# Attention interleaved with the MLP, MLP weights streamed, units of 384 tokens, a tick's scores in front of the MLP's half chunk

## The chip, the cores and the metric

One core of a Trainium2 chip. The metric is the device time of one execution in microseconds. Three runs of the kernel before took 727.87, 728.6 and 730.4 us, so the median is 728.6. TensorE (PE) does the matmuls, VectorE (DVE), ScalarE (ACT) and GpSimd (POOL) the rest, and SyncE (SP) issues all DMAs. Each engine works through its own list in order and waits on semaphores.

## What is computed

Three layers, all in float32:

```python
# q, k, v: 4 batches x 8 heads x 576 x 64; blocks of 64: query block i sees key blocks j <= i
attn = softmax(q @ k.T / 8, masked) @ v          # -> x: 2304 tokens x 512
h = x @ w_in                                     # 512 -> 2048
g = where(h >= 1, h, where(h <= -1, 0, (h + 1) ** 2 / 4))
y = g @ w_out                                    # 2048 -> 512
logits = y @ phi                                 # 32 slots, 4 for each of 8 experts
d = softmax over tokens(logits); slot_in = d.T @ y
slot_out = relu(slot_in @ w1[e]) @ w2[e]         # 512 -> 1024 -> 512
out = softmax over slots(logits) @ slot_out
```

## The kernel before

**Precision.** Scores and the MLP are computed with each operand split in a high part (float32r) and the rest. A product of the MLP is three matmuls: high by high, high by rest, rest by high. The scores put high parts and rests side by side on the 128 rows, so two matmuls do (L420, L422).

**Attention.** The 32 heads go as 16 pairs. A pair is six steps (`BINS`, L157): each scores one or two query tiles (`scores`, L402), VectorE takes the maxima (L865), ScalarE the exponentials (L702), GpSimd normalises (L1115), TensorE turns the probabilities (L436), ScalarE copies them out of PSUM (L714), and TensorE multiplies by v (`times_v`, L439, L456). Turning lags 11 steps behind the scores, the product with v 17. For each head VectorE splits q and k (L849, L850, L855) and GpSimd the rest of k (L1109); SP loads the raw heads (L296) and copies the high part of q to the second half (L310); the scores of the head wait for that copy.

**MLP.** All 16 chunks of 128 hidden columns of both weight matrices lie split in SBUF: 3 are loaded during attention, 13 when its buffers come free (`load_w`, L313). The raw weights are split by ScalarE (high part, L744) and VectorE (rest, L892). The tokens go in 8 units of 288. A step is one chunk of one unit: `first` (12 matmuls of 128x288, x by w_in, L493 to L495), the gate on ScalarE (L750) and VectorE (L922, L927), its split (L757 on ScalarE, L931 on VectorE), and two steps later `second` (12 matmuls of 128x288, w_out as the weights, L512 to L514) into banks 0 to 3. The hidden values of even and odd steps have a bank each (4 and 5). The first 16 or so MLP steps carry what is left of attention between their matmuls (`drain_of`, L184).

**Side work.** During the next unit TensorE turns y (L553), computes its logits with phi (L529, L537), turns the exponentials (L560) and adds d.T @ y (L568).

**Tail.** Behind the last unit come its own side work, the experts' two layers (L581, L611) and the output (L690). The weights of the experts are 16 tiles of 2 MB. Ten places hold the first ten; SP fills them from the last two units on, each when the MLP is done with what lay there (`load_expert`, L344). The other six go in quarters to places that layer 1 has read (L363).

The loops that order TensorE's work:

```python
for step in range(STEPS):
    attention_step(step)
for i in range(MLP_STEPS + LAG):
    ...
    if i < MLP_STEPS:
        first(i)
    if before is not None:
        attention_step(before)
    if i >= LAG:
        second(i - LAG)
    if behind is not None:
        attention_step(behind)
```

Of the kernel before, what the change touches and what calls it, by code (L numbers as in the profile page):

```python
# [11 lines left out]
P = 128  # L12
# [10 lines left out]
def build(nc, qk, v_main, v_tail, w_mlp, phi, w1, w2, out):  # L23
# [11 lines left out]
    U = S // 2  # L35
    UNITS = TOKENS // U
    TT = U // 3
    NT = 3 * UNITS
# [3 lines left out]
    EFC = EF // P  # L42
    pe, act, dve, pool, sp = nc.tensor, nc.scalar, nc.vector, nc.gpsimd, nc.sync

    with ExitStack() as ctx:
# [18 lines left out]
        l_tok = place("l_tok", [TT, NT, SLOTS])  # L64
        d_tok = place("d_tok", [TT, 3, SLOTS])
        slot_acc = place("slot_acc", [TT, DM])
        part = place("part", [P, U])
        exp_all = place("exp_all", [P, U])
        small = place("small", [P, 64])
        XH_AT = at[0]  # L70
        x_hi = place("x_hi", [P, 2, DC, U], F32R)
# [6 lines left out]
        YT_AT = at[0]  # L78
        y_t = place("y_t", [P, DC, U])
        masks = place("masks", [P, two_s + 64], F32, YT_AT)  # L80
        YTOK_AT = at[0]
        y_tok = place("y_tok", [TT, 3, DM])
        at[0] += 512
        X_AT = at[0]
        x = place("x", [P, UNITS, DC, U])
        x_lo = place("x_lo", [P, UNITS, DC, U], F32R, X_AT)
        W_AT = at[0]
        W_STEP = 8192
        w_raw, w_lo, w_hi = [], [], []
        for f in range(FF):  # L90
            w_raw.append(place(f"w_raw{f}", [P, 2, DM], F32, W_AT + f * W_STEP))
            w_lo.append(place(f"w_lo{f}", [P, 2, DM], F32R, W_AT + f * W_STEP))
            w_hi.append(place(f"w_hi{f}", [P, 2, DM], F32R, W_AT + f * W_STEP + W_STEP // 2))
        assert W_AT + FF * W_STEP <= SBUF_TOP


        EARLY = 3
        N_PROB, N_QK = 3, 4
# [3 lines left out]
        HEAD_W = 1280  # L102
        P_OFF = [0, 128, 384, 768]
        at[0] = XH_AT
        qk_raw = [place(f"qk_raw{i}", [P, QK_W]) for i in range(2)]
        assert at[0] <= G_AT + 512
        at[0] = YT_AT + 4 * QK_W
        v_sb = [place(f"v_sb{i}", [P, KB, 2, D]) for i in range(2)]
        stats = place("stats", [P, 2, 9])
        rsum = place("rsum", [P, N_PROB, 9])  # L110
        inv = place("inv", [P, N_PROB, 9])
        assert at[0] <= X_AT
        at[0] = W_AT + EARLY * W_STEP
        qk_1 = [place(f"qk_1{i}", [P, QK_W], F32R) for i in range(N_QK)]
        qk_2 = [place(f"qk_2{i}", [P, QK_W], F32R) for i in range(N_QK)]
        prob = [None] * N_PROB
        for p in range(pairs - N_PROB, pairs):
            prob[p % N_PROB] = place(f"prob{p % N_PROB}", [P, 2 * HEAD_W + S])
        prob_t = [place(f"prob_t{i}", [P, 2 * HEAD_W + KB * P]) for i in range(2)]
        assert at[0] <= W_AT + FF * W_STEP  # L120


        tile_at = [X_AT - 512, X_AT - 512 + 16384] + [W_AT + 2 * k * W_STEP for k in range(8)]
# [9 lines left out]

        W2_EARLY = {}
        for k, (e, q) in enumerate([(2, 0), (3, 0), (2, 1)]):
            offset = (XH_AT, XH_AT + 4096, tile_at[1] + 16384)[k]
            W2_EARLY[e, q] = place(f"w2_early{k}", [P, 2, DM], F32, offset)
        h_sb = [place(f"h_sb{g}", [P, EF], F32, G_AT + 4096 * g) for g in range(2)]
        y2_sb = [place(f"y2_sb{g}", [P, DM], F32, YT_AT + 2048 * g) for g in range(2)]
        so_r = place("so_r", [P, DM], F32R, YTOK_AT)  # L140
        slot_in = place("slot_in", [TT, DM], F32, YTOK_AT + 2048)
        st_sb = place("st_sb", [P, DC, SLOTS], F32, YTOK_AT + 4096)
        rs = place("rs", [TT, 2, NT], F32, YTOK_AT + 4608)
        c_at = tile_at[6]
        c4 = place("c4", [TT, NT, 4, SLOTS], F32, c_at)
# [9 lines left out]
        T4_LOW = BANK - 2 * P  # L155
        T4_AT = 3 * BANK - T4_LOW
        BINS = [[(0, 3, 0)], [(1, 3, BANK)], [(0, 1, 2 * BANK), (None, 4, T4_AT)],  # L157
                [(0, 2, 0), (0, 0, 384)], [(1, 2, BANK), (1, 0, BANK + 384)], [(1, 1, 2 * BANK)]]
        NB = len(BINS)
        NSTAT = sum(len(items) for items in BINS)  # L160
        STAT = {item[:2]: n for n, item in enumerate(item for items in BINS for item in items)}
        keys_of = lambda t: P * (t + 1) if t < 4 else S
        prob_at = lambda hd, t: 2 * HEAD_W if t == 4 else HEAD_W * hd + P_OFF[t]
        BLOCKS = [(hd, t, kb) for hd in range(2) for kb in range(4) for t in range(kb, 4)]
        T_COL = {(hd, kb): P * BLOCKS.index((hd, kb, kb)) for hd in range(2) for kb in range(4)}
        BLOCKS += [(None, 4, kb) for kb in range(KB)]
        N_FILL = -(-len(BLOCKS) // 4)
        Q_CUT = 2 * P
        RANGES = [(0, Q_CUT, 7, 0), (Q_CUT, T4, 7, 0), (T4, S, 7, T4 - Q_CUT)]
        PV = [[(0, 0)], [(0, 1)], [(1, 0)], [(1, 1), (1, 2)], [(1, 3), (2, 0), (2, 1)], [(2, 2), (2, 3), (2, 4)]]  # L170
        NORMALISE_AT = {0: [(0, 3), (0, 2), (0, 0), (0, 1)], 3: [(1, 3), (1, 2), (1, 0), (1, 1), (None, 4)]}


        T_LAG = 2 * NB - 1
        V_LAG = T_LAG + NB
        STEPS = NB * pairs
        DRAIN_TO = STEPS + V_LAG + 2
        PHI_FROM = 30
        W_EVERY, W_LOAD_AT, W_SPLIT_AT = 30, 5, 17
        LAG = 2  # L180
        AHEAD = 5
        MLP_STEPS = UNITS * FF

        def drain_of(i):  # L184

            if i == 0:
                return None, None
# [1021 lines left out]
```

## Time and profile before

| | |
|---|---|
| median of three runs | 728.6 us (727.87 to 730.4) |
| the profiled execution | 729.39 us, span 728.2 us, mean granted clock 0.97 |
| TensorE | 681.6 us busy, 94% of the span, 5134 matmuls |
| weight loads of TensorE | 582.8 us busy |
| VectorE, ScalarE, GpSimd | 416.5, 316.6 and 155.7 us busy |
| chain that ended last | TensorE 79%, DMA 8%, VectorE 6% |
| DMA | 77.48 MB, mean 106 GB/s |

The profile is of one execution. The span runs from its first instruction to its last; the execution's own time is 1.2 us longer. Durations of matmuls are longer than the distance between their starts, since they overlap in the array; the distance of starts is what a matmul costs in a gapless stretch. "Idle before" names what ended the wait in front of an instruction. PEclk is the granted clock of TensorE: 1.00 is 2.4 GHz, 0.50 is 1.2 GHz, and a number between is a mix of the two over the stretch.

### The profile page before, as it was taken

Reading aid. Unit: us, or ns where it says so; the run is one execution under the profiler, and the core shown is the slowest. Engines: PE = TensorE matmul, PEld = TensorE weight load, DVE = VectorE, ACT = ScalarE, POOL = GpSimd, SP = SyncE. Lnnn points to the kernel's source line nnn. Section 1 sums busy time; section 2 is a strip of 40 time slices with the busy share of each in tenths; the row PEclk is TensorE's granted clock in tenths of the full one; section 3 lists DMA queues with packets and bytes.
Section 4 is the critical chain, followed back from the end, with each engine's and each line's share of the span. In section 5 each row is a group of like instructions: output and inputs, shape, how many; then the busy total and the mean of one; then the engine's idle time right before and its main releaser. Section 6 shows DMA issues by size and latency. Waiting matters only on the chain.

```text
span 728.2 us, 13436 instructions
## 1 busy us (share of the span) xinstructions
PE 681.6 (94%) x5134; PEld 582.8 (80%) x5134; DVE 416.5 (57%) x862; ACT 316.6 (43%) x762; POOL 155.7 (21%) x221
## 2 busy tenths in 40 slices
PE   3599999999989999999999999999999999997976
PEld 2476776676778999999999999999999999993322
DVE  5888989989555664445445455445445445444314
ACT  4567767777654443333323333333333333322102
POOL 4688878768470000000000000000000000000000
PEclk9699999999999999999999999999999999997995
DMA  7748766785242200000000000000000017787966
GB/s 182 198 110 199 186 162 162 182 189 127 74 165 85 105 1 2 1 1 1 1 1 1 1 1 1 1 1 2 1 1 1 1 40 302 275 314 313 326 281 259
DMA packets 21696, 77.48 MB, mean 106 GB/s; under 512 B 3712, under 2 KB 4736, under 8 KB 20352
## 3 DMA queue, kind: packets, MB, share of 16 engines
q1 hardware_dynamic: 21632, 76.62, 34.1%
q8 instruction: 41, 0.67, 0.4%
q14 instruction: 23, 0.19, 0.1%
HBM read 66.65 MB, written 4.72 MB: 98 GB/s over the span
## 4 chain that ended last, share of the span: by engine, by line
PE 79%; DMA 8%; DVE 6%; issue 2%; ACT 2%; SPq 2%; DVEq 0%; ACTq 0%
PE banks L493 10%; PE banks L512 9%; PE banks L495 9%; PE banks L494 9%; PE banks L514 9%; PE banks L513 9%; PE banks L456 5%; PE banks L420 4%; DMA qk<-qk 4%; PE banks L436 4%; PE banks L422 3%; PE banks L581 2%; DMA w_sb<-w 2%; DVE stats L865 2%; DMA qk_raw<-qk 1%
## 5 line engine op out<-in xcount | busy, mean ns | idle before, releaser
L493 PE MATMUL banks<-x_hi,w_hi 128*128 128x288 f32 x512 | 155.2, 303 | 0.5 <-DVE w_lo L892 0.4
L512 PE MATMUL banks<-g_hi,w_hi 128*128 128x288 f32 x512 | 152.4, 298 | 0.0
L514 PE MATMUL banks<-g_hi,w_lo 128*128 128x288 f32 x512 | 151.2, 295 | 0.0
L494 PE MATMUL banks<-x_lo,w_hi 128*128 128x288 f32 x512 | 151.1, 295 | 0.0
L495 PE MATMUL banks<-x_hi,w_lo 128*128 128x288 f32 x512 | 150.8, 295 | 0.0
L513 PE MATMUL banks<-g_lo,w_hi 128*128 128x288 f32 x512 | 150.5, 294 | 0.0
L922 DVE SCALAR_TENSOR_TENSOR g_a<-g_a 128x288 f32<-128x288 f32 x128 | 58.7, 459 | 145.3 <-ACT g_a L750 144.8
L750 ACT ACTIVATE g_a<-banks,small 128x288 f32<-128x288 f32 x128 | 64.0, 500 | 144.1 <-PE banks L495 144.1
L757 ACT ACTIVATE g_hi<-g_full 128x288 fp32r<-128x288 f32 x128 | 56.8, 444 | 121.9 <-DVE g_full L927 121.9
L493 PEld LDWEIGHTS banks<-x_hi,w_hi 128*128 128x128 f32 x512 | 96.1, 188 | 13.0 <-issue 11.6
L1115 POOL TENSOR_SCALAR prob<-prob,inv 128x512 f32<-128x512 f32 (+2 forms) x144 | 98.5, 701 | 34.7 <-DVE inv L875 32.3
L931 DVE TENSOR_TENSOR g_lo<-g_full,g_hi 128x288 fp32r<-128x288 f32 x128 | 59.0, 461 | 70.2 <-ACT g_hi L757 70.2
L512 PEld LDWEIGHTS banks<-g_hi,w_hi 128*128 128x128 f32 x512 | 96.4, 188 | 1.6 <-issue 1.5
L513 PEld LDWEIGHTS banks<-g_lo,w_hi 128*128 128x128 f32 x512 | 96.3, 188 | 0.0
L495 PEld LDWEIGHTS banks<-x_hi,w_lo 128*128 128x128 f32 x512 | 96.2, 188 | 0.0
L494 PEld LDWEIGHTS banks<-x_lo,w_hi 128*128 128x128 f32 x512 | 96.2, 188 | 0.0
L514 PEld LDWEIGHTS banks<-g_hi,w_lo 128*128 128x128 f32 x512 | 96.1, 188 | 0.0
L702 ACT ACTIVATE prob<-banks,stats 128x512 f32<-128x512 f32 (+2 forms) x144 | 78.3, 548 | 38.5 <-DVE stats L865 37.4
L420 PE MATMUL banks<-qk 128*128 128x512 f32 (+2 forms) x192 | 70.4, 377 | 24.0 <-DMA qk<-qk 13.9
L420 PEld LDWEIGHTS banks<-qk 128*128 128x128 f32 x192 | 39.3, 205 | 46.7 <-DMA qk<-qk 22.6
L865 DVE TENSOR_REDUCE stats<-banks 128x1 f32<-128x512 f32 (+2 forms) x144 | 68.7, 514 | 8.2 <-PE banks L422 6.5
L714 ACT ACTIVATE prob_t<-banks 128x512 f32<-128x512 f32 (+1 forms) x112 | 59.7, 548 | 31.0 <-PE banks L436 30.7
(112 smaller groups left out, 831.9 us busy)
## 6 DMA issues: line engine op xcount, KB each, us to landing
w_sb<-w SPq DMA_DIRECT2D x10, 2048.0 KB, 8.4
qk_raw<-qk SPq DMA_DIRECT2D x64, 304.0 KB, 4.6
w_sb<-w SPq DMA_DIRECT2D x21, 512.0 KB, 10.4
w_raw<-w_mlp SPq DMA_DIRECT2D x16, 512.0 KB, 5.2
qk<-qk SPq DMA_DIRECT2D x32, 160.0 KB, 4.2
out<-o_sb SPq DMA_DIRECT2D x18, 256.0 KB, 3.1
v_sb<-v_main SPq DMA_DIRECT2D x16, 256.0 KB, 4.6
w_early<-w SPq DMA_DIRECT2D x3, 512.0 KB, 12.7
```

The costliest lines, as they stand in the source:

```text
L420: pe.matmul(flat[:, c + k0:c + k1], one[:, P * t:P * t + P], one[:, K_AT + k0:K_AT + k1], start=(h == of[0]), stop=False)
L493: pe.matmul(o, wh, xh, start=(c == 0), stop=False)
L494: pe.matmul(o, wh, xl, start=False, stop=False)
L495: mm = pe.matmul(o, wl, xh, start=False, stop=(c == DC - 1))
L512: pe.matmul(o, wh, gh, start=(f == 0), stop=False)
L513: pe.matmul(o, wh, gl, start=False, stop=False)
L514: mm = pe.matmul(o, wl, gh, start=False, stop=(f == FF - 1))
L702: act.activation(prob[b][:, o:o + keys_of(t)], flat[:, at_:at_ + keys_of(t)], ACT.Exp, bias=stats[:, p % 2, c:c + 1], scale=1.0, accum_out ...
L714: act.activation(prob_t[p % 2][0:rows, BANK * i:BANK * i + width], bank[0:rows, b, 0:width], ACT.Copy).then_inc(s_pt, 1)
L750: act.activation(g_a[:, i % 2, :], bank[:, 4 + i % 2, 0:U], ACT.Relu, bias=half, scale=0.5).then_inc(s_ga, 1)
L865: dve.tensor_reduce(stats[:, p % 2, c:c + 1], flat[:, at_:at_ + keys_of(t)], AX.X, ALU.max, negate=True).then_inc(s_max, 1)
L1115: pool.tensor_scalar(v, v, inv[:, b, c:c + 1], 1.0, ALU.mult, ALU.mult).then_inc(s_norm, 1)
```

## The change

Nearly everything between the loads and the tail is ordered anew. Time is cut into ticks. In an even tick from `M0` = 14 on TensorE does the `first` of one step, in an odd one the `second` of an earlier step.

- **Phases.** A pair of heads is three phases instead of six steps: tiles 2 and 0 of both heads, tile 1 of both with the common tile 4, tile 3 of both. Twelve phases (the first batch) run in 14 ticks without MLP. The next twelve are spread over ticks 12 to 43, three in 7 ticks, and the last 24 from tick 72 to 138, three in 8. Scores of a phase stand at its tick `SC`, turning 3 ticks later (2 in the prologue), the product with v another 2 (1) later.
- **Order in a tick.** TensorE: scores, then the half chunk, then turning, product with v, side work. ScalarE: gate or split of g, copies of turned blocks, exponentials, copy of x, split of a raw weight chunk. VectorE: maxima, gate or split of g, inverses, split of x, splits of heads.
- **Units of 384 tokens.** Six instead of eight. `first` has 12 matmuls of 128x384; `second` takes g as the weights and w_out as the moving operand: 9 matmuls of 128x512, which give y with tokens on the rows. y is turned afterwards for the logits (it was turned for the slots before).
- **PSUM.** Banks 0 and 1 hold scores, 2 and 3 in turn everything else of attention and side work (2 to 5 and 6, 7 too in the prologue), 4 to 6 y, and 7 alone the hidden values: `first` waits for the gate's ScalarE half of the step before.
- **Weights.** Chunks 0, 4, 8 and 12 stay in SBUF (`HOME`). The other twelve (`STREAM`) pass through a ring of four slots. In unit 0 the raw chunk is loaded, split by ScalarE (now all high parts) and GpSimd (the rest, VectorE before), and both halves are written to a scratch tensor in HBM; units 1 to 5 load the two halves (1 MB a chunk) from there.
- **x.** It is split straight from PSUM, ScalarE the high part, VectorE the rest, into a ring of three units.
- **Gate.** Both VectorE operations read SBUF alone (one read PSUM before).
- **Experts.** Four tiles are loaded from tick 146 on where attention's buffers were, two in the last unit, one behind the last `first`, and three when the last matmul of the MLP is done.

The core of the diff:

```diff
-    U = S // 2
+    NJ = 3
+    U = NJ * P
...
+    RING = 2 * S
...
+        N_RING = 4
+        HOME = list(range(0, FF, 4))
+        STREAM = [f for f in range(FF) if f not in HOME]
...
+        PRO_PHASES = 12
+        M0 = PRO_PHASES + 2
+        LAG = 2
+        TICKS = M0 + 2 * (MLP_STEPS + LAG)
+        first_tick = lambda i: M0 + 2 * i
+        second_tick = lambda i: M0 + 2 * (i + LAG) + 1
+        for a in range(PHASES):
+            if a < PRO_PHASES:
+                SC.append(a)
+            elif a < 2 * PRO_PHASES:
+                SC.append(PRO_PHASES + round((a - PRO_PHASES) * 7 / 3))
+            else:
+                SC.append(M0 + 58 + (a - 2 * PRO_PHASES) * 8 // 3)
+            TU.append(SC[a] + (2 if a < PRO_PHASES else 3))
+            PV.append(TU[a] + (1 if a < PRO_PHASES else 2))
...
+        split_w_at = {M0 + 2 * f - 5: f for f in range(FF)}
...
+            def load_raw(f):
+                s = slot_of(f)
+                if f not in HOME and STREAM.index(f) >= N_RING:
+                    n = STREAM.index(f)
+                    sp.wait_ge(s_y, Y_USED(STREAM[n - N_RING]))
+                    sp.wait_ge(s_keep[n % N_RING], 32 * (n // N_RING))
+                sp.dma_start(raw_slot[s][:].rearrange("p a n -> p (a n)"), w_mlp[f]).then_inc(s_w[s], 16)
+
+            def keep_split(f):
+
+                sp.wait_ge(s_wlo, f + 1)
+                for half, src in enumerate((lo_slot, hi_slot)):
...
+                    sp.dma_start(w_scr[f, half], src).then_inc(s_keep[slot_of(f) - len(HOME)], 16)
...
+                    if n >= N_RING:
+                        loads_at[second_tick(FF * u + STREAM[n - N_RING])] = (u, f)
+                    elif u:
+                        loads_at[second_tick(FF * (u - 1) + STREAM[n - N_RING])] = (u, f)
+            keep_at = {t + 1: f for t, f in split_w_at.items() if f in STREAM}
+            expert_at = {PV[PHASES - 1] + 8 + 8 * n: n for n in range(4)}
...
+            first_raw = [0, 1, 2, 3, 4, 5, 8, 12]
+            for t in range(TICKS):
+                if t in loads_at:
...
+                if t < len(first_raw):
+                    load_raw(first_raw[t])
...
+                for key in before["scores", a, g]:
+                    pe.wait_ge(*drained(key))
+                scores_group(a, g)
...
+                if i:
+                    pe.wait_ge(s_ga, i)
...
+                    o = bank[:, 4 + j, :]
+                    gh, gl = g_hi[:, i % 3, P * j:P * j + P], g_lo[:, i % 3, P * j:P * j + P]
+                    pe.matmul(o, gh, wh, start=(f == 0), stop=False)
+                    pe.matmul(o, gh, wl, start=False, stop=False)
+                    mm = pe.matmul(o, gl, wh, start=False, stop=(f == FF - 1))
...
+            for t in range(TICKS):
+                if t in scores_at:
+                    scores(scores_at[t])
+                if t >= M0:
+                    i, odd = divmod(t - M0, 2)
+                    if not odd and i < MLP_STEPS:
+                        first(i)
+                    if odd and i >= LAG:
+                        second(i - LAG)
+                for a, i in fills_at.get(t, []):
+                    transposes(a, i)
+                if t in pv_at:
+                    times_v(pv_at[t])
...
+            def split_w(f):
+                s = slot_of(f)
+                act.wait_ge(s_w[s], W_IN(0, f))
+                act.activation(hi_slot[s][:], raw_slot[s][:], ACT.Copy).then_inc(s_whi, 1)
...
+                    if i < MLP_STEPS and not odd:
+                        gate(i)
+                    if i < MLP_STEPS and odd:
+                        split_g(i)
+                if t < M0 and t in scores_at:
+                    exps(scores_at[t])
+                for a, i in fills_at.get(t, []):
+                    copy_fill(a, i)
+                if t >= M0 and t in scores_at:
+                    exps(scores_at[t])
+                if t in pv_at:
+                    copy_x(pv_at[t])
+                if t in split_w_at:
+                    split_w(split_w_at[t])
...
+                if t in scores_at:
+                    maxima(scores_at[t])
+                if 0 <= i < MLP_STEPS and not odd:
+                    gate(i)
...
+            def split_w_lo(f):
+                s = slot_of(f)
+                pool.wait_ge(s_whi, f + 1)
+                pool.tensor_tensor(lo_slot[s][:], raw_slot[s][:], hi_slot[s][:].bitcast(F32),
+                                   ALU.subtract).then_inc(s_wlo, 1)
```

## Rows read from the trace of the kernel before

**Rows 1.** Windows: stretch, length, busy (instructions) per engine, PEclk, DMA share, GB/s.

```profile
core 0 of [0], span 728.2 us
...
22.15:32.46 10.31, 6.84 (x25) 5.63 (x25) 9.17 (x18) 5.23 (x18) 6.05 (x7) 0.67 0.65 176
...
68.59:79.71 11.12, 11.12 (x98) 8.20 (x94) 10.13 (x20) 8.53 (x26) 8.96 (x12) 1.00 0.73 171
...
300.00:400.00 100.00, 100.00 (x752) 95.92 (x751) 49.20 (x111) 34.86 (x75) 0.00 (x0) 1.00 0.00 1
```

**Rows 2.** Chain that ended last, side work of two units: start us, us, what.

```profile
332.06 0.62 PE banks L529 x8
...
387.37 0.62 PE banks L529 x8
```

**Rows 3.** Timeline of PE: first scores of pairs 0, 1 and 4.

```profile
9.21 0.80 PE L420 MATMUL banks<-qk 128*128 128x512 f32 x1 [9.21 <-DMA qk<-qk]
...
22.15 0.77 PE L420 MATMUL banks<-qk 128*128 128x512 f32 x1 [0.58 <-ACT prob L702]
...
56.07 0.50 PE L420 MATMUL banks<-qk 128*128 128x512 f32 x1
```

**Rows 4.** Chain that ended last, the tail.

```profile
657.54 0.56 issue
...
691.92 14.92 DMA w_sb<-w
```

**Rows 5.** Timeline of PE in attention: start us, us, engine, line, form.

```profile
123.12 0.34 PE L422 MATMUL banks<-qk 128*128 128x384 f32 x1
123.30 0.22 PE L420 MATMUL banks<-qk 128*128 128x128 f32 x1
...
126.44 0.39 PE L422 MATMUL banks<-qk 128*128 128x512 f32 x1
126.67 0.60 PE L436 MATMUL banks<-ident,prob 128*128 128x128 f32 x4
```

**Rows 6.** Chain that ended last: VectorE's split, SP's copy, scores.

```profile
51.98 1.45 DVE qk L849
53.65 0.59 SPq L296
54.33 4.78 DMA qk<-qk
```

**Rows 7.** Groups by form: shapes, count, busy us, mean ns.

```profile
L1109 POOL TENSOR_TENSOR qk<-qk_raw,qk 64x576 fp32r<-64x576 f32 x32 | 47.0, 1469 | 23.4 <-DVE qk L850 21.5
L1115 POOL TENSOR_SCALAR prob<-prob,inv 128x512 f32<-128x512 f32 x32 | 33.4, 1044 | 34.7 <-DVE inv L875 32.3 <-POOL qk L1109 2.4
...
L1115 POOL TENSOR_SCALAR prob<-prob,inv 128x576 f32<-128x576 f32 x16 | 12.8, 802 | 0.0
...
L750 ACT ACTIVATE g_a<-banks,small 128x288 f32<-128x288 f32 x128 | 64.0, 500 | 144.1 <-PE banks L495 144.1
...
L744 ACT ACTIVATE w_hi<-w_raw 128x1024 fp32r<-128x1024 f32 x13 | 13.5, 1047 | 0.0
...
L892 DVE TENSOR_TENSOR w_lo<-w_raw,w_hi 128x1024 fp32r<-128x1024 f32 x16 | 19.6, 1228 | 0.6 <-ACT w_hi L744 0.3
```

**Rows 8.** DMA issues, landing of the raw weights, SP's timeline.

```profile
w_sb<-w SPq DMA_DIRECT2D x10, 2048.0 KB, 8.4
...
w_sb<-w SPq DMA_DIRECT2D x21, 512.0 KB, 10.4
...
DMA to landing us min/median/max: 3.5/5.2/8.7
...
196.03 2.95 SPq L326 DMA_DIRECT2D w_raw<-w_mlp  x5
```

**Rows 9.** Window in the tail, columns as in rows 1.

```profile
669.50:674.00 4.50, 4.50 (x24) 1.19 (x28) 3.45 (x6) 0.84 (x1) 0.00 (x0) 0.50 0.18 69
```

**Rows 10.** DMA from 580 to 660 us: packets, MB, share of 16 engines.

```profile
q1 hardware_dynamic: 1256, 18.48, 60.6%
```

More of the change, by code:

```diff
@@ new lines, in build @@
+        fill_tick = lambda a, i: TU[a] + (1 if i == 2 and a >= PRO_PHASES else 0)
+        scores_at = {SC[a]: a for a in range(PHASES)}
+        inverse_at = {SC[a] + 1: a for a in range(PHASES)}
+        pv_at = {PV[a]: a for a in range(PHASES)}
+        fills_at = {}
+        for a in range(PHASES):
+            for i in range(len(FILLS_OF[a % 3])):
+                fills_at.setdefault(fill_tick(a, i), []).append((a, i))
+        split_at, split_q_at = {}, {}
+        for h in range(2, heads):
+            t = SC[3 * (h // 2 - 1) + h % 2]
+            split_at[t] = h
+            split_q_at[t + 1] = h
@@ L199, in build, with score_col @@
+        for j in range(NJ):
+            hold_next(("turn_y", last, j), (0, 1, 2, 3))
+        for name in ("part", "sum", "turn_d", "slots"):
+            hold_next((name, last), (0, 1, 2, 3))
+        def score_col(a, g, c):
+            return BANK * bank_of["scores", a, g] + c - GROUPS[a % 3][g][0][2]
         s_masks, s_zero, s_band, s_diag = sem("s_masks"), sem("s_zero"), sem("s_band"), sem("s_diag")
@@ L203, in build @@
         s_v = [sem(f"s_v{i}") for i in range(2)]
-        s_w = [sem(f"s_w{i}") for i in range(FF)]
+        s_w = [sem(f"s_w{i}") for i in range(N_SLOT)]
+        s_keep = [sem(f"s_keep{i}") for i in range(N_RING)]
         s_phi = sem("s_phi")
@@ new lines, in times_v @@
+                pe.wait_ge(s_pt, max(COPIED[a, i] for i in range(len(FILLS_OF[r]))))
+                for key in before["pv", a]:
+                    pe.wait_ge(*drained(key))
+                steps = len(PV_OF[r][0])
+                for n in range(steps):
+                    for hd in range(2):
+                        blk, off, w, c, kb = PV_OF[r][hd][n]
+                        src = P * blk + off
+                        mm = pe.matmul(bank[64 * hd:64 * hd + 64, b, c:c + w], v_sb[p % 2][:, kb, hd, :],
+                                       prob_t[a % 2][:, src:src + w], start=(kb == 0),
+                                       stop=(n == steps - 1), skip_group_check=True)
@@ L653, in pe_program @@
+            for j in range(NJ):
+                side_turn_y(last, j)
             side_partial(last)
-            side_turn_y(last, 0)
-            side_turn_y(last, 1)
             side_logits(last)
-            side_turn_y(last, 2)
             side_turn_d(last)
@@ L820, in act_program @@
+            for j in range(NJ):
+                side_turn_y(last, j)
             side_logits(last)
-            side_turn_y(last, 2)
             act.wait_ge(s_row, 2)
```

1030 lines of the change are left out of this document (483 added, 547 removed).

## The prediction

> **What bounds the kernel now.** I read the windows first, then the timeline of TensorE, then the chain that ended last. In the long middle TensorE does nothing but the MLP, 100.00 us busy of 100 [rows 1], and a 128x288 matmul starts every 0.133 us (100 us over 752 of them, the side work of a unit included). A unit of 288 tokens takes 387.37 - 332.06 = 55.3 us [rows 2]; 16 steps of 24 matmuls are 51.2 of it, so its side work takes 4.1. In front of that, in the stretch from 68.59 us, attention too is gapless on TensorE: a pair of heads in 11.12 us, TensorE busy 11.12, VectorE 10.13, GpSimd 8.96, ScalarE 8.53 [rows 1]. TensorE idles where the kernel begins: pair 0 is scored at 9.21 us, pair 1 at 22.15, pair 4 at 56.07 [rows 3], and at 22.15 to 32.46 the granted clock is 0.67 [rows 1]. Behind the MLP the tail runs from 657.5 to 728.2 [rows 4]. Whoever wants to win here has only two reserves: fewer or wider matmuls, and the 35 us or so that the first 56 us lose.
>
> **The change, part by part.** All sums are for the span of 728.2 us; the profiled execution took 729.4, 1.2 more, and the median of the runs is 0.8 below that.
>
> MLP matmuls. The columns stay the same (24x288x128 = (12x384 + 9x512)x96), the count falls from 3072 to 2016. In the attention rows a 128x384 matmul is followed after 0.18 us and a 128x512 one after 0.23 [rows 5]; with 0.133 for 288 columns that is a slope near 0.42 ns a column, so 0.173 and 0.227. A step is then 12x0.173 + 9x0.227 = 4.12 us, and 96 steps **395.5 us** against 409.6 now. With the rows' rounded 0.18 and 0.23 it would be 406.
>
> Attention. The same tiles are scored, turned and multiplied; 36 steps of matmuls per pair become three coarser phases, some with narrower pieces. I keep 11.1 us a pair. Four pairs lie in the prologue, so 12x11.1 = **133 us** of it now stands between MLP half chunks.
>
> Side work of a unit: five units of 384 in front of the tail instead of seven of 288, 4.5 us each (4.1 with a third more columns in part of it): **22.5 us**. Where units 1 and 2 have theirs among attention, two PSUM banks serve it all: 2 us more.
>
> The prologue ends where the first MLP matmul starts. Before, pair 4 came at 56.07. VectorE's work per pair grows by about 1 us (three small inverses for one, four splits of x), and one chain stays: split of the odd head, copy of its high part by SP, scores. That is 0.59 + 4.78 us behind the split [rows 6], and what VectorE has in between is some 4 us. So pairs of 12.8 us in place of 11.3, from a pair 1 at 23 us: pair 4 at 61.5. Eight raw chunks of 512 KB now pass SP ahead of each tick's other loads, where one passed before; DMA was busy 0.65 in that stretch [rows 1], so they fit but lengthen each load: 3 us. Then phases 10 and 11 must be normalised, turned and multiplied before x is there (8.5 us), with GpSimd late by one weight split (2.6): **76 us**. Ends: 68 (nothing of this shows) and 86.
>
> Streaming in unit 0 is the new wait. From chunk 6 on the raw load is issued when TensorE has finished with the chunk whose slot it takes, and ScalarE's split of it stands in the same tick, in order, ahead of the next tick's gate, copies and exponentials. One link is: load, split on ScalarE 1.05 [rows 7], difference on GpSimd, three issues on SP (two write-backs and the next raw load) at 0.59 [rows 8]. The load took 3.5, 5.2 or 8.7 us (least, median, most) [rows 8]; I take 5.5, since 1 MB of write-backs goes ahead of it. GpSimd has no 128x1024 row; 64x576 took 1.469 [rows 7], by columns 2.6 us; VectorE's 1.23 for the same operation is the low end [rows 7]. So 5.5 + 1.05 + 2.6 + 1.8 = 11 us a link, and SP is serial: a write-back stands in its queue ahead of the next raw load. Chunks 6 and 7 are two ticks apart (a tick here is 2.06 + 11.1/7 = 3.65 us): ScalarE is free again 11 + 5.5 + 1.05 = 17.5 us after chunk 6 was asked for; TensorE runs out of what it may do (a PSUM bank that ScalarE has to empty) after about 10.5 (by its list: three half chunks at 2.06, and turning, products and scores of some 4.3). Wait 7 us. For chunks 10 and 11 the same working finds TensorE at its wait only after 16 us, since more attention lies in those ticks, and chunk 13 adds a little: 3. For 14 and 15 it is 13 us against 17.7: 5. Together **15 us**; with the load at 3.5 it is 4, at 8.7 about 27.
>
> The clock. Behind the gaps of the tail, 4.5 us of gapless matmuls from 669.5 to 674 still run at a granted clock of 0.50 [rows 9]. A wait of 5 to 7 us will do the same, at 4.5/2 = 2.2 us each for two of them: **4.5 us**; 0 to 9. TensorE: Matmul & The Clock Gate (section HAM oscillation), in the Trainium skill, says that a wait for data inside a matmul loop throws the array back to half clock each time; by that page all three waits would cost it, 6.6 us, and the sum would be 2 us more. The rows agree with it in the tail.
>
> Scores in front. In the tick of a phase's scores ScalarE does gate, two copies, then four exponentials, about 0.53 each (8.53 us a pair over 16 of them [rows 1]). The next phase's scores are now the first thing in their tick and need those exponentials done: 1.3 us a pair of TensorE waiting in units 2 and 3, 8 pairs, **10 us**; ends 0 and 3 a pair. Behind the half chunk that wait would have been covered by 2 us of matmuls. VectorE's maxima start earlier in return, but nothing waits for them sooner. In the pure MLP ticks the single bank of h costs nothing: the gate (0.5 for 288 columns [rows 7], some 0.6 now) has the 2.04 us of the other half chunk.
>
> Streaming from unit 1 on: 1 MB in four ticks, 8.2 us. 512 KB took 5.2 and 2 MB 8.4 us [rows 8], so about 6.3 with the second issue; I cost it at nothing, with 1.9 us to spare.
>
> The tail. Of 33.6 MB of expert weights 18.48 had come by 660 us [rows 10], 15.1 came later; now seven of sixteen 2.1 MB tiles, 14.7 MB, are there when the MLP ends, since the ring is in use to the end. The last quarter landed 14.92 us after 691.92 [rows 4], 49.3 us behind the MLP. Now 18.9 MB are left, but the stretch in which the queue ran dry fills up first, and the side chain is 2.5 us longer: **73 us** against 70.7. Ends 70 and 82.
>
> Sum: 76 + 395.5 + 133 + 22.5 + 2 + 15 + 4.5 + 10 + 73 = 731.5 of span, 732.7 of time, about **732** as a median. The MLP gives 14 and the filled gaps some 12, and the new waits take all of it.
>
> **Rivals.** First, the waits in unit 0 are hidden and the coarser phases run gapless (15 + 4.5 + 10 fall away, the prologue at 70): 696 to 714, middle 705. For it: in the 25.5 us of seven such ticks VectorE, the fullest by [rows 1], has 10.13 + 1 for attention and some 6 for the MLP, and TensorE may run ahead by two ticks. Against it: the order of ScalarE is fixed and a raw load cannot come before its slot is free.
>
> Second, the ring is late all through: if 1 MB lands as late as the 512 KB pieces of the tail, 10.4 us [rows 8], each of 20 triples waits 2 to 3 us, 780. It decides once a load takes more than 8.2 us. Against it: unit 4 and 5 have no other traffic. A low chance.
>
> Third, VectorE and GpSimd hold each other up. A row speaks for it: normalising 512 columns took 1044 ns, 576 only 802 [rows 7], so the first ones waited. Sixteen weight splits of 2.6 us, each holding up a gate for half its length, are 21 us if all of it reaches TensorE: about 750. SBUF — State Buffer (section SBUF: two separate sides) of the Trainium skill states that the two share a port pair, held for a whole instruction, and that a VectorE operation with two SBUF inputs takes it. By that rule the gate, now with both inputs in SBUF, is blocked by every weight split. The 1044 agrees with it.
>
> **How the numbers follow.** My case, the sum with its ends, holds 0.57: 720 to 745. The hidden waits hold 0.25 (705), VectorE against GpSimd 0.12 (750), the late ring 0.06 (780). A change of 0.3%, 2.2 us, is about what a measurement can tell from none. Of my own case 0.10 lies below 726.4, 0.13 within 2.2 us of 728.6, 0.34 above 730.8. So faster 0.10 + 0.25 = 0.35, same 0.13, slower 0.34 + 0.12 + 0.06 = 0.52. The range for 8 in 10 is 704 to 758: it leaves out the far half of the first rival, the late ring and the far end of the third.
>
> **What would show it.** First MLP matmul near 76 us; in unit 0, waits of TensorE and ScalarE that end on a raw load or on ScalarE's weight split, in three clusters, the clock at half behind the longest; TensorE waiting for exponentials about 1 us a pair in units 2 and 3; units 4 and 5 gapless at some 70 us each; the tail within 3 us of now. Wrong it is if unit 0 is gapless, if a wait of the first half chunk for streamed weights turns up in units 1 to 5, or if the prologue passes 86.

## The result and the profile after

The changed kernel takes **776.76 us** (median of four runs, 775.29 to 777.29) against 728.5 for the kernel before (four runs, 727.87 to 730.4): 1.0655 times as long, 95% interval 1.063 to 1.0679. The forecast was 732 in a range of 704 to 758. The side was right; 45 us were missing, and the time lies beyond the upper end.

The windows of the changed kernel, cut where the first matmul of each unit starts (columns as in rows 1): the prologue, units 0 to 5, the tail.

```profile
core 0 of [0], span 774.1 us
...
0.00:92.80 92.80, 56.57 (x424) 46.39 (x425) 52.05 (x125) 46.30 (x131) 47.01 (x59) 0.83 0.61 160
92.80:248.80 156.00, 115.45 (x737) 98.24 (x736) 89.83 (x140) 63.68 (x154) 75.92 (x93) 0.87 0.51 166
248.80:328.00 79.20, 78.36 (x420) 68.28 (x418) 41.24 (x77) 27.45 (x61) 8.40 (x9) 1.00 0.54 182
328.00:445.90 117.90, 113.19 (x790) 96.89 (x788) 73.75 (x158) 56.06 (x158) 38.54 (x44) 1.00 0.56 170
445.90:556.00 110.10, 106.36 (x737) 91.15 (x736) 58.97 (x132) 49.54 (x136) 26.08 (x33) 1.00 0.41 137
556.00:627.60 71.60, 71.60 (x368) 62.61 (x368) 30.51 (x58) 21.26 (x41) 0.00 (x0) 1.00 0.77 289
627.60:703.30 75.70, 75.70 (x387) 65.95 (x386) 31.57 (x60) 22.30 (x42) 0.00 (x0) 1.00 0.62 222
703.30:774.10 70.80, 52.28 (x352) 20.63 (x350) 23.22 (x43) 12.95 (x24) 0.00 (x0) 0.87 0.88 354
```

By the prediction's sum the first MLP matmul was due at 76 us and came at 92.80: 17 us. Unit 0 was to take 16 steps of 4.12, four pairs of 11.1, and 15 + 4.5 of waits and clock, 130 in all; it took 156.00: 26 us. Units 1 to 5 were to take 453 and took 454.5, the tail 73 and took 70.8. The cut moves two second half chunks (18 matmuls, 4.1 us) out of unit 0's window, and unit 5's ends with two more; by the work itself unit 0 is 30 us over, and units 1 to 5 are 2.6 under. Either way the whole miss stands in the first 249 us, and there TensorE is idle: 36 us of the prologue, 40.5 of unit 0.

**The prologue.** The first scores of pairs 1 to 4 in TensorE's timeline:

```profile
21.38 0.44 PE L519 MATMUL banks<-qk 128*128 128x384 f32 x1
...
39.54 0.41 PE L519 MATMUL banks<-qk 128*128 128x384 f32 x1
...
58.74 0.41 PE L519 MATMUL banks<-qk 128*128 128x384 f32 x1
...
82.25 0.69 PE L519 MATMUL banks<-qk 128*128 128x384 f32 x1
```

They are 18.2, 19.2 and 23.5 us apart, where the kernel before needs 11.3 [rows 3]. VectorE's timeline of the changed kernel between the scores of pair 2 and of pair 3 (start, length, engine, line, form, idle before):

```profile
47.60 0.17 DVE L960 RECIPROCAL inv<-inv 128x2 f32<-128x2 f32 x1
51.95 0.42 DVE L970 TENSOR_TENSOR x_lo<-banks,x_hi 128x256 fp32r<-128x256 f32 x1 [4.18 <-ACT x_hi L824]
52.29 0.48 DVE L932 TENSOR_SCALAR qk<-qk_raw 128x640 fp32r<-128x640 f32 x1
...
57.21 0.29 DVE L973 TENSOR_TENSOR x_lo<-banks,x_hi 128x128 fp32r<-128x128 f32 x1 [2.33 <-ACT x_hi L828]
57.41 0.21 DVE L975 TENSOR_TENSOR x_lo<-banks,x_hi 128x64 fp32r<-128x64 f32 x1
57.66 0.82 DVE L938 SCALAR_TENSOR_TENSOR qk<-qk_raw,qk 64x640 fp32r<-64x640 f32 x1
58.51 0.49 DVE L932 TENSOR_SCALAR qk<-qk_raw 128x640 fp32r<-128x640 f32 x1
```

SP's timeline, the copy of that head's high part:

```profile
59.71 0.54 SPq L394 DMA_DIRECT2D qk<-qk  x1
```

TensorE's timeline, the head's first scores:

```profile
64.20 0.69 PE L519 MATMUL banks<-qk 128*128 128x384 f32 x1 [4.71 <-DMA qk<-qk]
```

The heads' splits (L932, L938) stand in VectorE's list behind x_lo (L970 to L975), and x_lo waits for ScalarE's copy of x, which ScalarE makes at the end of its tick, behind the exponentials and the copies of turned blocks. So the odd head is split only at 58.51, SP issues its copy at 59.71, and TensorE stands before that head's scores until 64.20. The copy itself takes no longer than before: 4.5 us against 4.78 [rows 6].

**Unit 0.** The waits of ScalarE in the changed kernel from 90 to 250 us (line, what it waited for, us in all, times, longest):

```profile
ACT w_hi L835 <- DMA w_raw<-w_mlp: 39.1, 6, 9.8
ACT g_hi L848 <- DVE g_full L989: 25.8, 12, 3.7
```

TensorE's, of the same stretch:

```profile
PE banks L567 <- ACT prob_t L812: 29.1, 6, 7.6
```

The first of the six, in ScalarE's timeline:

```profile
131.49 1.06 ACT L835 ACTIVATE w_hi<-w_raw 128x1024 fp32r<-128x1024 f32 x1 [6.71 <-DMA w_raw<-w_mlp]
132.45 0.56 ACT L841 ACTIVATE g_a<-banks,small 128x384 f32<-128x384 f32 x1
132.92 1.07 ACT L812 ACTIVATE prob_t<-banks 128x512 f32<-128x512 f32 x2
```

In SP's:

```profile
124.22 0.85 SPq L403 DMA_DIRECT2D w_raw<-w_mlp  x1
```

In TensorE's:

```profile
133.65 1.76 PE L567 MATMUL banks<-prob_t,v_sb 128*64 128x128 f32 x14 [7.64 <-ACT prob_t L812]
```

Raw chunk 6 is issued at 124.22 and ScalarE's split of it starts at 131.49. Behind that split stand the gate (132.45) and the copies of turned probabilities (132.92), which TensorE's product with v has needed for 7.64 us. This is the new wait that the prediction named, and this first one has the length that it gave (7 us). The clock follows, in the windows around it:

```profile
126.00:133.60 7.60, 0.01 (x1) 0.00 (x0) 0.55 (x1) 2.11 (x4) 1.22 (x2) 0.50 0.56 213
133.60:138.00 4.40, 4.35 (x22) 3.57 (x23) 4.23 (x7) 1.19 (x3) 2.94 (x3) 0.51 0.00 0
138.00:142.00 4.00, 4.00 (x23) 3.62 (x22) 1.29 (x2) 0.00 (x0) 1.04 (x2) 1.00 0.85 234
```

For 4.4 us behind the wait TensorE is full and runs at 1.2 GHz.

A third thing shows in these rows. VectorE's first gate operation, which reads SBUF alone, is drawn out in unit 0, but not where GpSimd has nothing to do. The line's instructions in unit 0 (count, then least, median and longest duration in ns):

```profile
L986 DVE SCALAR_TENSOR_TENSOR g_full<-g_a x16: 557/2337/4059, 95.7 to 247.5; 128x384 f32<-128x384 f32 x16
```

And from 570 to 700 us:

```profile
L986 DVE SCALAR_TENSOR_TENSOR g_full<-g_a x29: 557/559/561, 571.9 to 697.9; 128x384 f32<-128x384 f32 x29
```

In that second stretch GpSimd runs nothing (0.00 busy in the windows of units 4 and 5). That leaves three suspects, which these experiments take one by one: VectorE's order in the prologue, ScalarE's in unit 0, and GpSimd beside VectorE. A second set asks what the place of the scores is worth. Where no count of runs stands with a time, it is that of one run; runs of one kernel here lie within 1.7 to 6.7 us of each other, so small differences are read from the windows too.

### The profile page after: what moved, and what is told of

Read it like the earlier page. It is cut to its first block, busy times and chain, and to the rows that moved or that the text cites. A ratio compares the mean times of both kernels' runs of the same rounds, so it can differ in the third digit from the quotient of the medians.

```text
span 774.1 us, 11689 instructions
## 1 busy us (share of the span) xinstructions
PE 669.5 (86%) x4202; PEld 550.1 (71%) x4202; DVE 401.1 (52%) x791; ACT 299.5 (39%) x741; POOL 195.9 (25%) x237
## 4 chain that ended last, share of the span: by engine, by line
PE 62%; DMA 7%; DVE 7%; ACT 6%; issue 4%; SPq 2%; POOL 1%; ACTq 0%; DVEq 0%; POOLq 0%
PE banks L590 8%; PE banks L610 8%; PE banks L592 8%; PE banks L591 8%; PE banks L612 7%; PE banks L611 7%; DMA w_raw<-w_mlp 5%; PE banks L567 4%; DVE g_full L986 3%; ACT prob L800 3%; PE banks L519 2%; PE banks L681 2%; PE banks L521 2%; DMA w_sb<-w 2%; PE banks L549 2%
## 5 line engine op out<-in xcount | busy, mean ns | idle before, releaser
L986 DVE SCALAR_TENSOR_TENSOR g_full<-g_a 128x384 f32<-128x384 f32 x96 | 79.4, 827 | 190.0 <-ACT g_a L841 189.6
L590 PE MATMUL banks<-x_hi,w_hi 128*128 128x384 f32 x384 | 134.5, 350 | 0.0
L1185 POOL TENSOR_SCALAR prob<-prob,inv 128x384 f32<-128x384 f32 (+2 forms) x144 | 99.0, 704 | 122.6 <-DVE inv L960 122.6
L592 PE MATMUL banks<-x_hi,w_lo 128*128 128x384 f32 x384 | 129.8, 338 | 0.0
L591 PE MATMUL banks<-x_lo,w_hi 128*128 128x384 f32 x384 | 129.3, 337 | 0.0
L841 ACT ACTIVATE g_a<-banks,small 128x384 f32<-128x384 f32 x96 | 55.8, 581 | 169.2 <-PE banks L592 169.2
L610 PE MATMUL banks<-w_hi,g_hi 128*128 128x512 f32 x288 | 118.8, 412 | 0.0
L611 PE MATMUL banks<-w_lo,g_hi 128*128 128x512 f32 x288 | 114.9, 399 | 0.0
L612 PE MATMUL banks<-w_hi,g_lo 128*128 128x512 f32 x288 | 114.9, 399 | 0.0
L800 ACT ACTIVATE prob<-banks,stats 128x384 f32<-128x384 f32 (+2 forms) x144 | 77.7, 556 | 49.5 <-DVE stats L950 29.6
L950 DVE TENSOR_REDUCE stats<-banks 128x1 f32<-128x384 f32 (+2 forms) x144 | 66.1, 511 | 13.3 <-PE banks L521 12.6
L549 PEld LDWEIGHTS banks<-ident,prob 128*128 128x128 f32 (+1 forms) x400 | 48.7, 148 | 31.4 <-POOL prob L1185 18.7
```

The costliest lines, as they stand in the source:

```text
L549: mm = pe.transpose(bank[0:keys, b, P * k:P * k + P], prob[a % 2][:, o:o + keys], ident[:])
L590: pe.matmul(o, wh, xh, start=(c == 0), stop=False)
L591: pe.matmul(o, wh, xl, start=False, stop=False)
L592: mm = pe.matmul(o, wl, xh, start=False, stop=(c == DC - 1))
L610: pe.matmul(o, gh, wh, start=(f == 0), stop=False)
L611: pe.matmul(o, gh, wl, start=False, stop=False)
```

## The experiments on the lost time

**1. The heads' splits ahead of x_lo** as long as no MLP runs.

```diff
-                if t in pv_at:
+                if t >= M0 and t in pv_at:
                     split_x(pv_at[t])
                 if t in split_q_at:
                     split_q(split_q_at[t])
                 if t in split_at:
                     split(split_at[t])
+                if t < M0 and t in pv_at:
+                    split_x(pv_at[t])
```

> Theory A (the prologue's 19 us a pair are VectorE's order: the odd head's splits stand behind the subtraction x_lo, which waits for ScalarE's copy of x, and the copy of q's high part, which the next scores need, starts only then): with the head's splits ahead of x_lo while no MLP runs, the odd head's q copy is issued some 3 us earlier in each of four pairs, the first MLP matmul comes at 78 to 83 us instead of 92.8, unit 0 keeps its 156 us, and the time falls from 776.8 to 763 to 768 us. Rival B (the prologue is bounded by ScalarE's exponentials and copies, one after the other): the first MLP matmul stays within 4 us of 92.8 and the time is 772 to 778.

Measured: 762.47 us. Pair 2 is scored at 39.34 and pair 3 at 53.53, 14.2 us apart, and TensorE's first MLP matmul starts at

```profile
79.91 0.34 PE L590 MATMUL banks<-x_hi,w_hi 128*128 128x384 f32 x1
```

12.9 us earlier; unit 0 stays at 156.1. Theory A holds (the time is 0.5 us below its range); most of the prologue's 17 us was this order.

**2. The weight splits two ticks later** from chunk 6 on, on ScalarE and GpSimd (the write-back goes with them).

```diff
-        split_w_at = {M0 + 2 * f - 5: f for f in range(FF)}
+        split_w_at = {M0 + 2 * f - (3 if f >= 6 else 5): f for f in range(FF)}
```

> The split of weight chunk 6 and of every later one stands two ticks later on ScalarE and GpSimd. Theory A (unit 0's excess of 26 us is ScalarE standing in its order before a raw weight chunk that has not landed, 39 us of such waiting, while TensorE needs ScalarE's copies of the probabilities): that waiting falls below 12 us, unit 0 (first MLP matmul to the first matmul of unit 1) takes 125 to 138 us instead of 156, and the time falls to 750 to 760. Rival B (VectorE and GpSimd hold each other up over the weight splits): the waiting on the raw chunks falls, but VectorE's gates stay at a median of over 1.5 us in unit 0, and unit 0 stays above 148. Rival C (the split comes too late for the first matmuls that use it): unit 0 above 160 with TensorE waiting for w_lo.

Measured: 740.25 us, below theory A's range. ScalarE's waits from 90 to 250 us in this kernel:

```profile
ACT w_hi L835 <- DMA w_raw<-w_mlp: 2.7, 1, 2.7
```

TensorE's:

```profile
PE banks L567 <- ACT prob_t L812: 4.5, 5, 2.1
```

The window of its unit 0:

```profile
93.00:213.90 120.90, 108.42 (x737) 93.31 (x737) 85.33 (x140) 63.26 (x154) 73.12 (x79) 0.96 0.65 214
```

Unit 0 falls from 156.0 to 120.9, by 35.1 us. The same 737 matmuls are busy 108.42 us where they were 115.45, so 7.0 of it goes with the clock (0.96 after 0.87), and the other 28.1 is idle time. The gates of unit 0 still have a median of 1606 ns. The edit also moves the write-back and GpSimd's part of the split; experiments 3 and 4 take these by themselves.

**3. Only the write-back later** (the narrow form of the theory: a ring of load, split, write-back and next load).

```diff
-            keep_at = {t + 1: f for t, f in split_w_at.items() if f in STREAM}
+            keep_at = {t + 5: f for t, f in split_w_at.items() if f in STREAM}
```

> Only the write-back of the split weights moves, four ticks later on SyncE; the splits stay where they are. Theory A in its narrow form (it is a ring: SyncE waits with the write-back of a chunk for GpSimd's low part, only behind it issues the next raw chunk, and ScalarE and then GpSimd wait for that): the raw chunks are issued 5 us or more earlier, ScalarE's wait for them falls from 39 to below 20 us, unit 0 takes 132 to 146 us instead of 156, time 752 to 767. Rival (the raw chunk is late for other reasons: the slot comes free late, or SyncE stands at other waits): unit 0 stays at 150 or more, time 770 or more.

Measured: 777.0 us; ScalarE's waits for raw chunks are 37.5 us, unit 0 takes 156.4. The rival holds, so SP's serial write-back isn't what closes the ring. The raw loads are issued no earlier: the first and the fourth of unit 0 31.5 and 77.7 us behind the first MLP matmul, against 31.4 and 77.4 in the changed kernel. SP's own waits from 90 to 215 us show where they stand now:

```profile
SPq L394 <- DVE qk L933: 33.3, 7, 6.9
SPq L403 <- PE banks L612: 29.4, 4, 16.3
```

The raw loads (L403) now wait for the second half chunk (L612) that frees their slot. By the program's order that half chunk stands on TensorE behind the product that waits for ScalarE's copies, and those stand behind the split of the raw chunk. So the ring runs through ScalarE's and TensorE's orders. Two ticks of slack on ScalarE open it (experiment 2); time saved on SP doesn't.

**4. The weights' low part on VectorE**, where the kernel before has it [rows 7], at the end of VectorE's splits in the tick.

```diff
-                pool.wait_ge(s_whi, f + 1)
-                pool.tensor_tensor(lo_slot[s][:], raw_slot[s][:], hi_slot[s][:].bitcast(F32),
+                dve.wait_ge(s_whi, f + 1)
+                dve.tensor_tensor(lo_slot[s][:], raw_slot[s][:], hi_slot[s][:].bitcast(F32),
...
```

> The subtraction that gives a weight chunk's low part goes from GpSimd (2.35 us each) to VectorE, where the kernel before has it at 1.23 us. Theory B (the two engines hold each other up): the median of VectorE's gates in unit 0 falls from 2.3 us to 0.56, and unit 0 takes 132 to 142 us instead of 156; the time falls to 755 to 766. Theory A (ScalarE waits in its order for the raw chunk): the gates get short just the same, but ScalarE's wait for the raw chunks stays at 30 us or more and unit 0 stays at 150 to 158; the time is 770 to 778.

Measured: 771.37 us. The median of the gates falls to 551 ns, but ScalarE still waits 38.6 us for raw chunks, and unit 0 takes 149.5, just under theory A's 150 to 158. Theory A: the gates were drawn out, but only 6.5 us of it reached unit 0.

**5. Experiments 1 and 2 together.**

> Both of the edits that paid: the head's splits ahead of x_lo in the prologue, and the weight splits from chunk 6 on two ticks later. If the two losses stand in different stretches (prologue 13 us, unit 0 35 us) they add: 776.8 - 14.3 - 36.5 = 726, range 723 to 730, that is the time of the kernel before within 0.5%. Rival: what is gained in the prologue is given back in unit 0, whose raw chunks and heads then come due at other times: 732 or more.

Measured: 728.52 us (eight runs, 726.41 to 730.64); 1.0023 of the kernel before, interval 1.0005 to 1.0041. The two gains add but for 2.5 us: the first MLP matmul comes at 82.0, unit 0 takes 121.5. With two orders mended the slowdown is all but gone.

**6. Experiments 1, 2 and 4 together.**

> As the kernel with both edits, with the weights' low part on VectorE. With ScalarE's stall gone, the lock between VectorE and GpSimd is what is left of unit 0's excess if theory B holds there: the gates fall to 0.56 us and unit 0 from 121 to 108 to 116 us, time 713 to 722. Rival: VectorE has no room for 16 subtractions of 1.23 us each, 20 us in all, and TensorE waits for it: unit 0 at 120 or more, time 725 or more.

Measured: 721.04 us (six runs, 717.87 to 724.56); 0.9923 of the kernel before, interval 0.9897 to 0.9949. The gates of unit 0 in this kernel, 81 to 195 us:

```profile
L986 DVE SCALAR_TENSOR_TENSOR g_full<-g_a x16: 540/556/1660, 84.3 to 193.6; 128x384 f32<-128x384 f32 x16
```

The window of its unit 0:

```profile
81.40:194.90 113.50, 104.86 (x737) 91.35 (x736) 83.23 (x153) 63.66 (x154) 48.73 (x75) 0.98 0.66 215
```

Unit 0 goes from 121.5 to 113.5: the two engines holding each other up was worth 8 us with ScalarE's stall gone (6.5 with it, experiment 4), although VectorE now makes the low parts as well.

**7. x_lo one tick later still** in the prologue, on top of experiment 6.

```diff
-                if t < M0 and t in pv_at:
-                    split_x(pv_at[t])
+                if t < M0 and t - 1 in pv_at:
+                    split_x(pv_at[t - 1])
+                if t == M0 - 1 and t in pv_at:
+                    split_x(pv_at[t])
```

> As the kernel with both edits and the low part of the weights on VectorE (721.0 us), and in the prologue VectorE makes x_lo of a phase one tick later, behind the next phase's maxima and the head's splits. Theory (the prologue's 14.2 us a pair still hold VectorE's waits for ScalarE's copy of x, the longest 2.6 us, while the next maxima could be taken): the first MLP matmul comes at 72 to 78 us instead of 81.4, time 711 to 718. Rival (x_lo's bank is then released too late for the next turning, and TensorE waits instead): 720 to 726.

Measured: 729.97 us (1.0041, interval 1.0019 to 1.0063), 9 us worse than experiment 6, and the first MLP matmul at 91.1. TensorE's waits from 20 to 85 us:

```profile
PE banks L567 <- DVE x_lo L970: 11.0, 3, 4.8
PE banks L567 <- DVE x_lo L978: 6.8, 3, 4.3
```

The rival, and at a higher price than it gave: x_lo also frees the PSUM bank, and the product with v (not the turning) waits for it. In experiment 6 no such wait stands among TensorE's from 20 to 81 us. One tick later is too late for x_lo.

## The experiments on the place of the scores

**8. Scores behind the half chunk, and the gate ahead of the maxima**, in the changed kernel.

```diff
 # TensorE
-                if t in scores_at:
-                    scores(scores_at[t])
                 if t >= M0:
...
                         second(i - LAG)
+                if t in scores_at:
+                    scores(scores_at[t])
 # VectorE
-                if t in scores_at:
-                    maxima(scores_at[t])
                 if 0 <= i < MLP_STEPS and not odd:
                     gate(i)
                 if 0 <= i < MLP_STEPS and odd:
                     split_g(i)
+                if t in scores_at:
+                    maxima(scores_at[t])
```

> TensorE makes a tick's scores behind the half chunk and VectorE the gate ahead of the row maxima; all else as in the changed kernel. By the rows of the changed kernel (from unit 1 on TensorE waits 3.6 us in all for the exponentials, and the sum of its work fills units 2 and 3) the place of the scores is worth little: 770 to 783 us, the prologue at 92.8 as before. Rival: the place of the scores is what makes the kernel slow; then it falls below 760, or, if it pays, rises above 790.

Measured: 793.32 us (1.09 of the kernel before, interval 1.0874 to 1.0927), 16.5 us slower than the changed kernel, 13 of them in unit 0 (169.2). The expected reading was wrong, the rival's number came. But this edit moves two things.

**9. The same two moves on the mended kernel** (experiment 5).

> As the kernel with both edits, with the scores behind the half chunk and the gate ahead of the maxima. If the place of the scores was worth 16.5 us only because ScalarE stood late in unit 0 (an exponential that starts late there delays everything in ScalarE's order), it is worth 3 to 9 us here: 729 to 735. Rival: the place is worth as much without the stalls: 740 to 745.

Measured: 743.89 us, 15.4 more than 728.5. So the stall in unit 0 isn't the reason.

**10 and 11. One of the two moves at a time**, on the mended kernel: first TensorE's alone, then VectorE's alone.

> As the kernel with both edits (heads first, weight splits later; 728.5 us), and only TensorE's order undone: the scores stand behind the half chunk, while VectorE keeps the maxima ahead of the gate. Theory P (TensorE's place of the scores is what is worth 15 us: the maxima, the exponentials and all that follows on ScalarE start a half chunk later): 742 to 750, most of it in unit 0. Theory D (VectorE's order is what is worth it): 727 to 734.

> As the kernel with both edits (728.5 us), and only VectorE's order undone: the gate or the split of the gated values stands ahead of the row maxima, while TensorE makes the scores in front. Theory P (the place on TensorE decides): 727 to 733. Theory D (the place on VectorE decides, since a gate waits for ScalarE, and ScalarE's next exponentials wait for the maxima behind it): 738 to 745.

Measured, with 5 and 9 beside them:

| mended kernel, us | maxima ahead of the gate | gate ahead of the maxima |
|---|---|---|
| scores in front of the half chunk | 728.5 | 771.0 |
| scores behind the half chunk | 727.3 | 743.9 |

728.5 is the median of eight runs, the other three are one run each. Theory D holds in kind, but experiment 11 is far above its range of 738 to 745. With the maxima ahead, TensorE's order is worth nothing that can be told here; VectorE's is worth 16.6 or 42.5 us. With the gate ahead, scores in front cost another 27.1. ScalarE's waits for the maxima from 82 us to the end of unit 0, with the maxima ahead (experiment 5):

```profile
ACT prob L800 <- DVE stats L950: 4.3, 4, 1.7
```

With the gate ahead (experiment 11):

```profile
ACT prob L800 <- DVE stats L950: 18.1, 10, 3.2
```

A gate waits for ScalarE, the maxima in its way only for TensorE. Whoever puts the gate first makes the exponentials wait for maxima whose scores are there, and with the scores in front TensorE then waits for those exponentials in turn: in units 2 and 3 of experiment 11 its waits include

```profile
PE banks L519 <- ACT prob L800: 10.1, 7, 1.6
PE banks L549 <- ACT prob L800: 8.5, 7, 1.4
```

and the two units take 245.8 us, against 227.9 in experiment 5.

**12. TensorE's order alone undone in the changed kernel**: the named edit by itself.

> The changed kernel with nothing but TensorE's order undone: a tick's scores behind the half chunk; the prologue, the weight splits and VectorE's order stay as changed. By the pair measured on the mended kernel (728.5 and 727.3) the place of the scores is worth nothing: 772 to 779, unit 0 within 3 us of 156 and units 2 and 3 together 3 to 5 us shorter. Rival: with unit 0 stalled by the raw chunks, scores behind the half chunk come later still and it costs 5 us or more: 782 to 795.

Measured: 771.79 us (four runs, 770.61 to 775.21; 1.0618 of the kernel before, interval 1.0591 to 1.0645), 5 us less than the changed kernel's 776.76. The intervals of the two ratios (1.0591 to 1.0645, 1.063 to 1.0679) overlap a little, so the times alone hardly tell the two apart. The windows of units 2 and 3:

```profile
329.70:445.10 115.40, 112.22 (x790) 97.67 (x788) 74.90 (x158) 56.80 (x158) 39.23 (x44) 1.00 0.55 173
445.10:553.60 108.50, 105.66 (x737) 91.75 (x736) 59.68 (x132) 50.08 (x136) 26.14 (x33) 1.00 0.41 141
```

They are 4.1 us shorter (223.9 against 228.0). Unit 0 ends 2.0 us later (250.8 against 248.8; its window is 2.4 longer, and now holds the first tick's scores too). So the scores in front cost some 4 us in units 2 and 3, where the prediction had them at 10, and give back about 2 in unit 0.

**13. The three edits that paid, with the scores behind the half chunk.**

> The three edits that paid (heads first, weight splits later, low part on VectorE; 721.0 us) with the scores behind the half chunk. If the 4 us that units 2 and 3 gained without the low part's move are gained here too: 716 to 719, and unit 0 stays within 2 us of 113.5. Rival: VectorE, which now holds the weights' low parts too, stands at the maxima for scores that come later, and unit 0 takes 117 or more: 722 to 727.

Measured: 719.54 us (five runs, 718.86 to 720.56); 0.9896 of the kernel before, interval 0.9878 to 0.9913. Units 2 and 3 give the same 4 us (223.9). Unit 0 ends 2.8 us later than in experiment 6 (197.7 against 194.9; its window, 117.0 against 113.5, now holds the first tick's scores too) and takes most of it back: each theory is right about its stretch, the time lies between their ranges, and experiment 6 and this one can't be told apart. Both beat the kernel before, by about 1%.

## Why the prediction was wrong

**The prologue, the step that failed first.** "What VectorE has in between is some 4 us" summed VectorE's work and left out its order. The chain of split, copy and scores was the right one, and the copy's length too. But between the pairs VectorE waits for ScalarE's copy of x, 4.18 and 2.33 us in one pair, ahead of the heads' splits. A pair takes 18 to 23.5 us, not 12.8, pair 4 comes at 82.25, not 61.5. What follows it was put too long (14.5, measured 10.5), which hid 4 us. Experiment 1 moves the splits, and 13 of the 17 us are gone. With 92.80 us the prologue also passed the 86 that the prediction gave as a sign of being wrong.

**Streaming in unit 0, the step mis-sized.** The mechanism, the place and the first wait (7 us, measured 7.64) were right. The sum was not: the later chunks were costed at 3 and 5 us as if each came upon a TensorE on time. Six waits of 29.1 us in all, four of them of 5.1 to 7.6, came in place of three of 15 (27 was the upper end). The load is not the term that was off: the raw loads of unit 0 landed 5.6 us after their issue (median; 3.3 to 8.0), and 5.5 were taken. A late half chunk makes the next raw load late (experiment 3). With the 7.0 us of clock, put at 4.5, the order costs 35.1 by experiment 2, and 19.5 were forecast. The prediction also blamed SP's write-back, which stands ahead of the next raw load; experiment 3 shows that it is not the limit.

**The third rival was real and was left out of the sum.** The gates of unit 0 have a median of 2337 ns where 559 is their own length. GpSimd's 128x1024 subtraction takes 2366 ns (2.6 estimated). The price was given as 21 us if all of it reached TensorE. The sixteen gates take 33.8 us where 9.0 would do, so 24.8 are lost on VectorE; experiment 4 shows 6.5 us of it in unit 0, experiment 6 shows 8. By the Trainium skill, SBUF — State Buffer (section SBUF: two separate sides), a VectorE operation with two SBUF inputs is blocked for a whole GpSimd instruction that reads SBUF and started first. The rows of the longest gate agree (last section).

**Scores in front.** The 10 us of waiting for exponentials turned out to be some 4. TensorE's waits in the changed kernel from 250 to 560 us hold

```profile
PE banks L519 <- ACT prob L800: 3.6, 6, 0.6
```

and experiment 12 gains 4.1 us in units 2 and 3. The sentence behind it, that the maxima start earlier "but nothing waits for them sooner", was too strong: ScalarE's exponentials wait for the maxima, unit 0 ends 2 to 3 us later with the scores behind (experiments 12 and 13), and VectorE's order is the largest effect of the order of a tick (experiments 10 and 11). It is no part of the miss, since the changed kernel has the maxima ahead. That units 1 to 5 came so near their sum (454.5 against 453) is partly luck: these 6 us were put too high, and the cut adds 4.1.

**The clock.** A long wait costs what was said: 4.4 us at a granted clock of 0.51, 2.2 us lost, much as in [rows 9]. There were four of them instead of two. But not every wait does it. Two products with v in the changed kernel's unit 0, in TensorE's timeline:

```profile
169.29 0.95 PE L567 MATMUL banks<-prob_t,v_sb 128*64 128x128 f32 x13 [2.10 <-ACT prob_t L812]
...
183.92 1.98 PE L567 MATMUL banks<-prob_t,v_sb 128*64 128x256 f32 x12 [7.38 <-ACT prob_t L812]
```

The windows behind them:

```profile
169.20:173.20 4.00, 3.91 (x31) 3.64 (x32) 2.62 (x5) 0.71 (x2) 3.59 (x4) 1.00 0.90 283
183.90:187.90 4.00, 3.98 (x18) 3.35 (x19) 0.92 (x3) 2.08 (x6) 0.00 (x0) 0.50 0.93 294
```

The wait of 2.10 us left the clock at 2.4 GHz, the one of 7.38 brought it to 1.2. The Trainium skill, TensorE: Matmul & The Clock Gate (section HAM oscillation), tells of a matmul loop in which every wait for data does it, and the prediction took that for any wait. The waits of that loop are longer than 2.10 us; the trace agrees for the long waits alone.

**What was right.** The MLP: matmuls of 384 and 512 columns start 0.173 and 0.23 us apart, and unit 4, with nothing but MLP and side work, takes 71.6 (70.4 by the sum). Streamed weights from unit 1 on cost nothing: TensorE shows no wait for them, and the two halves land 3.3 and 4.4 us after their issue (medians, 250 to 556 us). The tail took 70.8 against 70.7 before. The first rival's gapless unit did not come about even with all three mended: unit 0 takes 113.5 us with TensorE busy 104.86, and where its sum needed a prologue of 70 us, the best one measured is 79.9. One reading of the kernel before was loose: the 35 us that its first 56 us "lose" are fewer: TensorE idles for 21.6 of them, and its mean clock of 0.85 costs 8.4 at most (0.15 of 56).

**What stays open.** In experiment 6 TensorE still idles 8.6 us in unit 0, and a pair of the prologue takes 14.2 us (38.93 to 53.17) against 11.3. Which order or buffer holds these wasn't tried, apart from experiment 7.

## What to carry to other kernels

Sum the work of an engine, then read its list in order: a wait for data in it is a wait for everything behind it, and both losses here were a piece of work with less hurry (x_lo, the split of a raw chunk) ahead of work that TensorE was waiting for. Where a load's slot is freed by the engine that the load holds up, lateness comes round again, so the first wait isn't the price; slack on the waiting engine opens the ring. And when an order is said to be worth something, move each engine's part of it alone: here VectorE's part was worth far more than TensorE's.

## What was not expected of the hardware

One VectorE operation can be held up by two instructions of GpSimd that follow each other. The longest gate in VectorE's timeline of the changed kernel:

```profile
198.24 4.06 DVE L986 SCALAR_TENSOR_TENSOR g_full<-g_a 128x384 f32<-128x384 f32 x1 [0.23 <-ACT g_a L841]
```

GpSimd's timeline beside it:

```profile
198.09 1.43 POOL L1176 TENSOR_TENSOR qk<-qk_raw,qk 64x576 fp32r<-64x576 f32 x1 [2.69 <-DVE qk L933]
199.49 2.39 POOL L1190 TENSOR_TENSOR w_lo<-w_raw,w_hi 128x1024 fp32r<-128x1024 f32 x1
```

The gate, 0.56 us by itself, lasts over both of GpSimd's subtractions and ends 0.42 us behind the second (202.30 against 201.88). Two of unit 0's sixteen gates, of 4.05 and 4.06 us, met such a pair. Twelve of the sixteen overlap a 128x1024 subtraction, and each of these ends 0.40 to 0.43 us behind it; the other four take 0.56 to 0.72 us.
